# Attention and two expert layers: another order of head pairs in batch 0, masks and idle matmuls moved

### Which function is being tuned?

```python
scores = scale * np.matmul(q, k.transpose(0, 1, 3, 2))
rel = pos[:, None] - pos[None, :]
mask_local = (rel >= 0) & (rel < stride)                      # stride = 32
mask_strided = (rel >= 0) & (pos[None, :] % stride == pos[:, None] % stride)
masks = np.stack([mask_local if h < H // 2 else mask_strided for h in range(H)], axis=0)
scores = np.where(masks[None, :, :, :], scores, -1000000000.0)
attn = np.exp(scores - np.max(scores, axis=-1, keepdims=True))
attn = attn / (np.sum(attn, axis=-1, keepdims=True) + 1e-09)
x = np.matmul(attn, v)                                        # (1152, 512) when the heads are joined
x = _moe_ref(x=x, **moe_kwargs)                               # 8 experts, all used, Sinkhorn weights
return _moe2_ref(x=x, **moe2_kwargs)                          # 8 experts, the best 2 of each row
```

### Which lines change?

Batch 0 takes its pairs in the order 2, 3, 0, 1 (strided first); batch 1 keeps 0, 1, 2, 3. Every place that took the pair from the count modulo 4 takes it from the table. GpSimd makes the strided mask ahead of the local one, and the masks and the bfloat16 identity have semaphores of their own. Of the ten idle matmuls at the start, four stand behind the turning of the first keys. The rule for the idle matmuls of units 3 to 8 (three in a strided unit, one in a local one) goes by the new order.

```diff
+PAIR_OF = (2, 3, 0, 1, 0, 1, 2, 3)
...
-WARM_START, WARM_FIRST, WARM_FROM, WARM_LOCAL, WARM_STRIDED = 10, 6, 3, 1, 3
+WARM_START, WARM_KEYS, WARM_FIRST, WARM_FROM, WARM_LOCAL, WARM_STRIDED = 6, 4, 6, 3, 1, 3
...
         def load_rows(eng, g, n, src, into):
-            b, c = g // PAIRS, g % PAIRS
+            b, c = g // PAIRS, PAIR_OF[g]
...
+            pool.iota(apart[:, :], pattern=[[-1, SP_ROWS]], base=SP_ROWS, channel_multiplier=1
+                      ).then_inc(apart_ready, 1)
             pool.memset(ident[:, :], 0.0).then_inc(pool_chain, 1)
             pool.memset(identb[:, :], 0.0).then_inc(pool_chain, 1)
-            pool.memset(mask_l[:, :, :, :], 0.0).then_inc(pool_chain, 1)
...
             pool.affine_select(out=identb[:, :], in_=identb[:, :], compare_op=ALU.not_equal, fill=1.0, base=0,
-                               pattern=[[-1, P]], channel_multiplier=1).then_inc(mask_l_ready, 1)
+                               pattern=[[-1, P]], channel_multiplier=1).then_inc(identb_ready, 1)
+            pool.wait_ge(apart_done, 1)
+            pool.affine_select(out=mask_s[:, :], ...).then_inc(mask_s_ready, 1)
+            for i in range(2):
+                pool.memset(kT[i][:, 0:STRIDE], 0.0).then_inc(pad_ready, 1)
+            link(pool.memset(mask_l[:, :, :, :], 0.0))
...
             for n in range(2):
                 for half in range(2):
                     transpose_half(0, n, half)
-            pe.wait_ge(mask_l_ready, 2)
-            pe.wait_ge(pad_ready, 2)
+            keep_warm(WARM_KEYS, banks[0])
+            pe.wait_ge(identb_ready, 1)
+            pe.wait_ge(mask_s_ready, 1)
             for U in range(UNITS):
                 g = U // 2
-                if U == 2 * LOCAL_PAIRS:
-                    pe.wait_ge(mask_s_ready, 1)
+                if U == 2 * PAIR_OF.index(0):
+                    pe.wait_ge(mask_l_ready, 1)
+                    pe.wait_ge(pad_ready, 2)
...
-                    keep_warm(WARM_LOCAL if g % PAIRS < LOCAL_PAIRS else WARM_STRIDED, psS(U + 1, 0))
+                    keep_warm(WARM_LOCAL if PAIR_OF[g] < LOCAL_PAIRS else WARM_STRIDED, psS(U + 1, 0))
```

More of the change, by code:

```diff
@@ L299, in moe_stack_kernel @@
         small_in = sem("small_in")
-        ident_ready, mask_l_ready, pad_ready = sem("ident_ready"), sem("mask_l_ready"), sem("pad_ready")
+        ident_ready, identb_ready = sem("ident_ready"), sem("identb_ready")
+        mask_l_ready, pad_ready = sem("mask_l_ready"), sem("pad_ready")
         apart_ready, apart_done, mask_s_ready = sem("apart_ready"), sem("apart_done"), sem("mask_s_ready")
@@ L393, in unit_shape @@
         def unit_shape(U):
-            return (QT, 3, P) if (U // 2) % PAIRS < LOCAL_PAIRS else (SP_ROWS, 4, SP_ROWS)
+            return (QT, 3, P) if PAIR_OF[U // 2] < LOCAL_PAIRS else (SP_ROWS, 4, SP_ROWS)
         @block.sync
@@ L523, in link @@
                 pool.wait_ge(pool_chain, n[0])
+            pool.iota(apart[:, :], pattern=[[-1, SP_ROWS]], base=SP_ROWS, channel_multiplier=1
+                      ).then_inc(apart_ready, 1)
             pool.memset(ident[:, :], 0.0).then_inc(pool_chain, 1)
             pool.memset(identb[:, :], 0.0).then_inc(pool_chain, 1)
-            pool.memset(mask_l[:, :, :, :], 0.0).then_inc(pool_chain, 1)
-            n[0] = 3
+            n[0] = 2
             pool.wait_ge(pool_chain, 1)
@@ L532, in _ @@
                                pattern=[[-1, P]], channel_multiplier=1).then_inc(ident_ready, 1)
-            pool.wait_ge(pool_chain, 3)
+            pool.wait_ge(pool_chain, 2)
             pool.affine_select(out=identb[:, :], in_=identb[:, :], compare_op=ALU.not_equal, fill=1.0, base=0,
-                               pattern=[[-1, P]], channel_multiplier=1).then_inc(mask_l_ready, 1)
+                               pattern=[[-1, P]], channel_multiplier=1).then_inc(identb_ready, 1)
+            pool.wait_ge(apart_done, 1)
+            pool.affine_select(out=mask_s[:, :], in_=mask_s[:, :], compare_op=ALU.is_ge, fill=NEG,
+                               base=0, pattern=[[-1, SP_ROWS]], channel_multiplier=1).then_inc(mask_s_ready, 1)
+            for i in range(2):
+                pool.memset(kT[i][:, 0:STRIDE], 0.0).then_inc(pad_ready, 1)
+            link(pool.memset(mask_l[:, :, :, :], 0.0))
             link(pool.affine_select(out=mask_l[:, :, :, :], in_=mask_l[:, :, :, :], compare_op=ALU.is_gt, fill=NEG,
@@ L542, in _ @@
                                base=-STRIDE, pattern=[[1, P]], channel_multiplier=0).then_inc(mask_l_ready, 1)
[L543 to L550, removed]
             for U in range(UNITS):
@@ L719, in x_cols @@
         def x_cols(t, U):
-            b, c, half = U // (2 * PAIRS), (U // 2) % PAIRS, U % 2
+            b, c, half = U // (2 * PAIRS), PAIR_OF[U // 2], U % 2
             if c < LOCAL_PAIRS:
@@ L764, in queries @@
                     act.wait_ge(scores_ready, 4 * (g - 1))
-                act.activation(T_cols(qT[g % 2], g % PAIRS, 0, half), by(psX[half], SP_ROWS), ACT.Copy,
+                act.activation(T_cols(qT[g % 2], PAIR_OF[g], 0, half), by(psX[half], SP_ROWS), ACT.Copy,
                                scale=DH ** -0.5).then_inc(qT_act, 1)
@@ L1037, in keys @@
                     dve.wait_ge(scores_ready, 4 * (g - 1))
-                dve.tensor_copy(T_cols(kT[g % 2], g % PAIRS, STRIDE, half), by(psX[half], SP_ROWS)
+                dve.tensor_copy(T_cols(kT[g % 2], PAIR_OF[g], STRIDE, half), by(psX[half], SP_ROWS)
                                 ).then_inc(kT_ready, 1)
@@ L1045, in queries @@
                     dve.wait_ge(scores_ready, 4 * (g - 1))
-                dve.tensor_scalar(T_cols(qT[g % 2], g % PAIRS, 0, 1), by(psX[1], SP_ROWS), DH ** -0.5, None, ALU.mult
+                dve.tensor_scalar(T_cols(qT[g % 2], PAIR_OF[g], 0, 1), by(psX[1], SP_ROWS), DH ** -0.5, None, ALU.mult
                                   ).then_inc(qT_dve, 1)
@@ L1530, in scores @@
             def scores(U):
-                g, c, half = U // 2, (U // 2) % PAIRS, U % 2
+                g, c, half = U // 2, PAIR_OF[U // 2], U % 2
                 rows, tiles, w = unit_shape(U)
@@ L1571, in values @@
                 if half == 0:
-                    n_v = sum(6 if j % PAIRS < LOCAL_PAIRS else 2 for j in range(g % 2, g + 1, 2))
+                    n_v = sum(6 if PAIR_OF[j] < LOCAL_PAIRS else 2 for j in range(g % 2, g + 1, 2))
                     pe.wait_ge(v_in[g % 2], 16 * n_v)
```

### Where does the old version spend its time?

The page is one execution under the profiler, slowest core; times in us unless marked ns, Lnnn a source line. Parts: engine busy times, 40 slices in busy tenths (PEclk is TensorE's granted clock), DMA queues, the critical chain, the costliest instruction groups (busy, mean ns, idle before and its releaser), DMA issues.

```text
span 1157.2 us, 19458 instructions
## 1 busy us (share of the span) xinstructions
PE 1133.1 (98%) x6998; PEld 1007.2 (87%) x6998; DVE 745.9 (64%) x1342; ACT 447.6 (39%) x945; POOL 353.6 (31%) x383
## 2 busy tenths in 40 slices
PE   8899999999999999999999999999999999999997
PEld 5678998898999898999999898999989888888885
DVE  5776545876875876876776688452168655666563
ACT  4773124434433433443343443331143333434332
POOL 3332266533333433343333335200000322222221
PEclk8999999999999999999999999999999999999999
DMA  7713101411320321231141120260003666655653
GB/s 178 193 40 116 64 1 56 128 37 56 96 66 21 110 73 37 73 92 56 41 123 38 55 74 19 73 227 20 28 19 114 185 172 187 184 168 151 176 149 69
DMA packets 120554, 108.87 MB, mean 94 GB/s; under 512 B 23664, under 2 KB 95344, under 8 KB 120480
## 3 DMA queue, kind: packets, MB, share of 16 engines
q1 hardware_dynamic: 113624, 93.53, 26.5%
q0 software_dynamic: 5680, 14.06, 5.8%
q10 hardware_dynamic: 1176, 0.30, 0.1%
HBM read 96.95 MB, written 10.91 MB: 93 GB/s over the span
## 4 chain that ended last, share of the span: by engine, by line
PE 92%; DVE 3%; ACT 2%; issue 1%; DMA 1%; POOL 1%; SPq 0%; POOLq 0%; DVEq 0%; ACTq 0%
PE bank L1803 8%; PE bank L1804 8%; PE bank L1805 8%; PE bank L1757 8%; PE bank L1759 7%; PE bank L1761 7%; PE bank L1631 7%; PE bank L1633 7%; PE bank L1632 7%; PE bank L1617 6%; PE bank L1619 6%; PE bank L1618 6%; PE bank L1888 1%; ACT prs L787 1%; PE bank L1916 1%
## 5 line engine op out<-in xcount | busy, mean ns | idle before, releaser
L1803 PE MATMUL bank<-w2hi,hS 128*128 128x512 f32 x432 | 168.5, 390 | 0.0
L1804 PE MATMUL bank<-w2lo,hS 128*128 128x512 f32 x432 | 168.4, 390 | 0.0
L1805 PE MATMUL bank<-w2hi,hS 128*128 128x512 f32 x432 | 168.1, 389 | 0.0
L635 POOL TENSOR_TENSOR s<-u,s 128x256 f32<-128x256 f32 (+1 forms) x48 | 38.7, 806 | 329.0 <-DVE u L1288 329.0
L1631 PE MATMUL bank<-w2hi,hhi 128*128 128x512 f32 (+1 forms) x336 | 133.7, 398 | 0.0
L1633 PE MATMUL bank<-w2hi,hlo 128*128 128x512 f32 (+1 forms) x336 | 131.9, 392 | 0.0
L1632 PE MATMUL bank<-w2lo,hhi 128*128 128x512 f32 (+1 forms) x336 | 131.8, 392 | 0.0
L1757 PE MATMUL bank<-xhi,wop 128*128 128x320 f32 (+1 forms) x384 | 115.0, 300 | 1.5 <-ACT s L896 1.2
L1759 PE MATMUL bank<-xlo,wop 128*128 128x320 f32 (+1 forms) x384 | 113.5, 296 | 0.0
L1761 PE MATMUL bank<-xhi,wop 128*128 128x320 f32 (+1 forms) x384 | 113.4, 295 | 0.0
L1067 DVE SCALAR_TENSOR_TENSOR hlo<-bank,hhi 128x336 fp32r<-128x336 f32 (+1 forms) x112 | 58.5, 523 | 69.7 <-ACT hhi L927 41.4
(11 more groups left out here) (267 smaller groups left out, 2736.3 us busy)
## 6 DMA issues: line engine op xcount, KB each, us to landing
w1p<-in_moe_w_dram SPq DMA_DIRECT2D x96, 256.0 KB, 3.4
w1raw<-in_moe_w_dram SPq DMA_DIRECT2D x44, 512.0 KB, 5.5
w2raw<-in_moe_w_dram SPq DMA_DIRECT2D x44, 512.0 KB, 5.6
w2p<-in_moe_w_dram SPq DMA_DIRECT2D x48, 256.0 KB, 3.0
qkraw<-in_q_dram SPq DMA_DIRECT2D x16, 144.0 KB
out_dram<-ysb POOLq DMA_DIRECT2D x3, 768.0 KB, 9.7
x1rows<-acc SPq DMA_DIRECT2D x9, 256.0 KB, 2.0
qkraw<-in_k_dram SPq DMA_DIRECT2D x14, 144.0 KB
```

What stands on the lines that cost most here:

```text
L1803: pe.matmul(y[:, :], hh, w2hi[:, f, :], start=(p == 0 and fi == 0), stop=False)
L1804: pe.matmul(y[:, :], hh, w2lo[:, f, :], start=False, stop=False)
L1805: ins = pe.matmul(y[:, :], hl, w2hi[:, f, :], start=False, stop=(p == POS - 1 and fi == 1))
```

### How long did it take before?

| what | value |
|---|---|
| time, median of 3 runs (lowest, highest) | 1155.02 us (1153.77, 1156.08) |
| span of the profiled execution | 1157.2 us |
| PE busy | 1133.1 us (98%) |
| DVE, ACT, POOL busy | 745.9, 447.6, 353.6 us |
| chain that ended last, by engine | PE 92%, DVE 3%, ACT 2%, issue 1%, DMA 1%, POOL 1% |
| ten idle matmuls at the start | 1.26 us to 5.31 us |
| first keys turned by PE | from 7.79 us, 0.83 us |
| strided mask done by GpSimd | 6.08 us |
| distance between the first scores of neighbouring units, 1 to 9, leaving out units 4 to 5 | 3.75 to 4.33 us |
| granted clock 9 to 15 us, 54 to 58 us | 0.50 |
| granted clock 16 to 52 us | 1.00 |

### What was predicted before the run?

The attention stage was taken as bound by latency (rows land, are turned, scored, exponentiated), its gain reaching the end unchanged because TensorE is busy from about 90 us. Start 1.5 + order 0.7 + idle matmuls 0.4 = 2.6 us: 1152.4 us, range 1149.4 to 1155.8.

### Faster or slower?

Run time went up by 0.51%.

| what | before | after |
|---|---|---|
| time, median | 1155.42 us (5 runs, 1153.77 to 1156.28) | 1162.69 us (5 runs, 1161.06 to 1162.87) |
| ratio to before, 95% interval | | 1.0051 (1.0037 to 1.0065): slower |
| span of the profiled execution | 1157.2 us | 1160.8 us |
| TensorE busy in it | 1133.1 us | 1139.4 us |

The profiled executions differ by less (3.6 us) than the medians (7.3 us). That of before was a long one for its kernel: its span alone, 1157.2 us, is longer than any of the five times. Further down it is seen what the executions differ in.

A forecast was written before the change was run, and what follows sets the result against it.

The forecast's parts named there:

- a later uncertainty of 1 to 2 us: Later clock drop, 0.50 at 54 to 58 us: the shifted work may shorten or lengthen it by 1 to 2 us.
- The strongest way to slower: Early six idle matmuls don't raise clock; turnings, four more at half clock; local units lose it again: 1157.5 us; slower 0.12.
- The start: Loads to first scores: whole-row loads bring earlier turnings, against four idle matmuls behind the keys; net 1.5 us gained, 0 to 3.
- the first turning: TensorE's first turning, at 6.48 us before: expected 1.5 to 2.5 us earlier with whole 2 KB rows loaded.
- the four idle matmuls behind the keys: Ahead of the first scores: they cost 1.8 us at half clock, partly hidden under the copy of the keys.
- The order: Batch 0, strided units first: no change from local to strided units (4.9 us apart, other neighbours 3.8 to 4.3); 0.7 us gained.
- Fewer idle matmuls in the local units: Units 4 to 7 have one instead of three, unit 3 has three: perhaps 0.4 us gained at full clock.
- The masks: Mask order on GpSimd at the start: it has slack; no term in the sum.

### Why was the prediction wrong?

The change was predicted to gain 2.6 us (1152.4 us, range 1149.4 to 1155.8) and made the kernel slower: 1162.69 us against 1155.42 us, ratio 1.0051 (1.0037 to 1.0065).

**The main cause** is the clock of TensorE. With the strided pairs first, units 1 and 2 no longer hold it: they are strided, and the idle matmuls (matmuls whose result nobody uses) begin only with unit 3. In the trace after, the granted clock falls from 1.00 to 0.50 at 22.3 us and stays there until 42.8 us. TensorE is then busy without a break and sets the pace: from unit 3 to unit 6 the units lie 6.0 to 6.7 us apart instead of 4.1 to 4.9 us, and units 2 to 6 take 23.2 us instead of 17.2 us. That this is the cause, two runs show from either side: with three idle matmuls each added in units 1 and 2 the kernel took 1153.97 us, 8.7 us less than after (7.5 us by the ratios to before); with the old order of pairs alone put back it took 1157.08 us and the stretch was gone. By the mean clock of each execution, none or one idle matmul each lost it in every one, two in six of twelve, three in none.

What it is in the strided units that loses the clock is shown only in part. More work holds it, and with less work (the mask matmuls of units 1 and 2 left out) the old order lost it too in its one trace. But TensorE was busy for 2.93 of the 4 us from 18 to 22 us, just ahead of the fall, and for 2.94 of 4 us in a stretch of the old order that held the clock. So its busy time alone doesn't decide, and no run tests whether the kind of matmul does.

**The step that failed** was to take the clock of units 1 to 3 as given. The prediction asked of each unit whether its idle matmuls lie on the path (a price of 0.4 us) and saw in the clock only a later uncertainty of 1 to 2 us. It did not ask whether the strided units, now at a place without idle matmuls, still hold the clock. The runs showed that they don't: 20.5 us at half clock, 6.0 us lost from unit 2 to unit 6. A hint was there: in the kernel before, a local unit's mask and scores keep TensorE for 0.53 and 0.90 us, a strided one's for 0.44 and 0.74 us, and the strided units had three idle matmuls (0.81 us) each. The strongest way to slower had the start right in the trace after (turnings and the four idle matmuls at half clock) and the kind of mechanism too (the clock lost once more), but put the loss into the local units with one idle matmul and the time at 1157.5 us. Three instead of one idle matmul in the later local units changed nothing: 1161.07 us.

**The start**, forecast as 1.5 us gained, gave nothing. Loads of whole rows were issued in 0.82 instead of 1.88 us and the first turning came 1.2 us earlier, where 1.5 to 2.5 us had been said. Single traces are a coarse measure of that: the first turning began at 5.12 to 6.12 us in eleven traces of the new order and at 5.99 to 7.12 us in five of the old one, about 1 us earlier on the average. But six idle matmuls did not bring the clock up before the first turnings: sixteen of them took 2.50 us, where eight had taken 0.70 us, and the four idle matmuls behind the keys took 1.91 us. Of that 1.4 us were on the path, as the forecast had it (1.8 us, partly hidden): left out, the first scores began at 8.53 us. Unit 0's scores began at 9.89 us (before: 9.60) and unit 1's at 15.25 us (15.29). With all ten idle matmuls first and idle matmuls from unit 1 on, they began at 7.84 and 10.71 us, and the kernel took 1151.42 us; with the split it took 1153.97 us. So having four of the ten behind the keys costs about 2.6 us by the medians of two sets of runs (1.8 us by their ratios to before). Where the clock came up, the gain of the start was larger than forecast: 1.8 us at unit 0's scores (9.60 to 7.84 us), and 4.6 us at unit 1's, for the most part because unit 0 then ran at full clock and not at half as before. The forecast had no term for that.

**The order**, forecast as 0.7 us gained because batch 0 has no change from local to strided units any more, gained nothing: with the clock held, units 1 to 9 take 35.0 us in the new order, with three idle matmuls each in units 1 and 2, and 33.7 us in the old one, with one each. The interval of 4.9 us that had been put down to that change is there in the new order too, between units 5 and 6 (28.09 to 32.99 us), which are both local. The term was a reading of one interval with no cause behind it.

**Fewer idle matmuls in the local units**, forecast as 0.4 us gained, can't be seen: with the clock held, two instead of one in each gave the same ratio to before, 0.9970 both times.

**The masks** cost nothing, as said: the old order with ten idle matmuls first and the masks as after has a ratio to before of 1.0003 (0.9993 to 1.0013).

Without the loss of the clock the forecast would have been right in sign. With the split kept and idle matmuls from unit 1 on the ratio is 0.9986 (0.9977 to 0.9994). With ten first as well it is 0.9970 (0.9958 to 0.9981), against 1.0005 (0.9995 to 1.0016) with the old order. That the last one, 1151.42 us, is close to the 1152.4 us forecast is in part luck: that kernel has another start, and more than half of its gain at unit 1 is the clock of unit 0, which wasn't in the sum.

What stays open is why the clock, once lost, stayed away for 20.5 us in the new order (37.5 us with ten idle matmuls first and none in units 1 and 2), and only for 6.8 us in the old order when its units 1 and 2 were made lighter by leaving out their mask matmuls.

### What carries over to other kernels?

When work is reordered, ask of every stretch that runs with gaps on TensorE whether it still keeps the clock, not only what lies on the path. Filler matmuls belong to the place in time, so they must be placed anew when other work moves there. The busy share of a stretch did not foretell it here; the test is a run with filler matmuls added. Look at the mean granted clock of each execution: a time that falls into two clusters (1155 and 1161 us here) is a clock that is sometimes lost, and a median between them describes no execution. An interval in a trace is worth a term of the sum only when its cause is known.

### What did the runs show of the hardware?

The clock can be lost without a long gap. In the kernel after, TensorE was busy for 1.64 and 1.29 us of the two 2 us stretches before the clock fell, its longest wait 0.68 us; in the kernel before, with 1.55 and 1.44 us, it held. The Trainium skill, "TensorE: Matmul & The Clock Gate", section "Why this matters for your kernels", warns of idle gaps between bursts of matmuls. The trace shows that this isn't the only way: its waits ahead of the fall were of 0.26 and 0.68 us. Which property of the stretch lost the clock no run shows.

A busy TensorE does not by itself bring the clock back. In the kernel after it was busy from 24 to 42 us for 2.00 of every 2.00 us at a granted clock of 0.50, with small score, turning and value matmuls among few large ones.

Where the clock comes up differs between executions. After the same six idle matmuls in the same order of pairs, eight turnings took 0.69 us in one trace of seven; in the others sixteen took 2.50 us. After ten idle matmuls in the old order, eight took 0.70 us in one trace and 1.19 us in two. The same page, section "What you observe", says that the point of the transition varies from run to run, and the traces agree.
